# Placing the routed rows on GpSimd instead of VectorE in a kernel of two expert mixtures

### What does this kernel compute?

```python
N, D, E, F = 14336, 192, 8, 1024          # tokens, width, experts, hidden
x = attention(x)                           # 7-tap convolution, softmaxed weights per head
# mixture 1: one expert a token
e = argmax(x @ w_gate);  g = softmax(x @ w_gate)[e]
x = g * (relu(x @ w1[e]) @ w2[e])
# mixture 2: two experts a token, noisy gate
l = x @ w_gate2 + log1p(exp(x @ w_noise)) * noise
e1, e2 = top2(l);  s1, s2 = softmax(l[e1], l[e2])
out = s1 * expert(x, e1) + s2 * expert(x, e2)
```

### What does the change do?

Of routing, VectorE keeps finding and marking the experts, and the share's denominator and its reciprocal. ScalarE copies the ranks from PSUM to SBUF (`take_ranks`). GpSimd makes the weights and the positions itself in nine instructions ahead of each slot's sends, joined by a semaphore of its own. The marks, chosen experts, ranks, exponentials and shares become rings of eight. The expert's offset now goes into `chosen` (number times CAP), and the mark for an empty row is raised to fit. The fourth send waits for the next slot's marks instead of its positions.

```diff
-NO_EXPERT = float(1 << 15)
+NO_EXPERT = float(1 << 20)
...
                 def gap_exp(s):
                     act.wait_ge(r_gap_ready, s + 1)
-                    act.wait_ge(r_pos_ready, s)
-                    nc.scalar.activation(e2[:], dm[:], ACT.Exp).then_inc(r_exped, 1)
+                    act.wait_ge(row_free, s)
+                    nc.scalar.activation(e2[:, bass.ds(s % RING, 1), :].rearrange("p o a -> p (o a)"), dm[:], ACT.Exp).then_inc(r_exped, 1)
+
+                def take_ranks(s):
+                    act.wait_ge(r_rank_done, s + 1)
+                    act.wait_ge(row_free, s)
+                    nc.scalar.activation(ranks[:, bass.ds(s % RING, 1)].rearrange("p o a e -> p (o a e)"), bank[7][:, 0:SUBS * E],
+                                         ACT.Copy).then_inc(ranks_out, 1)
...
+                    if m == 0:
+                        take_ranks(s)
                     weigh_y(s)
...
                 def mark_two(s, link):
...
-                def place(s, link):
-
-                    dve.wait_ge(r_exped, s + 1)
-                    for a in range(SUBS):
-                        V.scalar_tensor_tensor(wt2[:, a, :], hot[:, 1, a, :], e2[:, a:a + 1], hot[:, 0, a, :], ALU.mult, ALU.add)
-                    link(V.tensor_scalar(den[:], e2[:], 1.0, 1e-9, ALU.add, ALU.add))
-                    dve.wait_ge(r_rank_done, s + 1)
-                    ranks = bank[7][:, 0:SUBS * E].rearrange("p (a e) -> p a e", a=SUBS)
-                    V.tensor_tensor(at[:], bc(ranks.unsqueeze(1), [P, 2, SUBS, E]), hot[:], ALU.mult)
-                    V.reciprocal(den[:], den[:])
+                    dve.wait_ge(r_rank_done, s)
                     link(V.tensor_tensor(count2[:, 0, :], count2[:, 1, :], both[:, 1, :], ALU.add))
                     dve.wait_ge(row_free, s)
                     r = bass.ds(s % RING, 1)
-                    V.reduce_sum(posf[:], at[:], AX.X)
-                    link(V.tensor_tensor(row[:, r, :, WEIGHTS:WEIGHTS + E].rearrange("p o a e -> p (o a) e"), wt2[:],
-                                         bc(den[:].unsqueeze(2), [P, SUBS, E]), ALU.mult))
-                    V.scalar_tensor_tensor(pos[:, r].rearrange("p o k a -> p (o k) a"), chosen[:], float(CAP), posf[:],
-                                           ALU.mult, ALU.add).then_inc(r_pos_ready, 1)
-                    dve.wait_ge(r_pos_ready, s + 1)
...
+                    V.tensor_tensor(count2[:, 1, :], count2[:, 0, :], both[:, 0, :], ALU.add).then_inc(r_mask_ready, 1)
+
+                def share_of(s, link):
+
+                    dve.wait_ge(r_exped, s + 1)
+                    r = bass.ds(s % RING, 1)
+                    link(V.tensor_scalar(den[:], e2[:, r].rearrange("p o a -> p (o a)"), 1.0, 1e-9, ALU.add, ALU.add))
+                    V.reciprocal(share[:, r].rearrange("p o a -> p (o a)"), den[:]).then_inc(share_ready, 1)
...
                 def second_ranks(s):
                     pe.wait_ge(r_mask_ready, s + 1)
-                    pe.wait_ge(r_pos_ready, s)
+                    pe.wait_ge(ranks_out, s)
...
             def store_rows(i, r):
 
                 s = i * RING + r
-                until(
-                    (y2_ready, s + 1),
-                    (r_pos_ready, s + 1),
-                )
+                until((ranks_out, s + 1))
+                G.tensor_tensor(at[:], bc(ranks[:, r].unsqueeze(1), [P, 2, SUBS, E]), hot[:, r], ALU.mult).then_inc(r_placed, 1)
+                until((share_ready, s + 1))
+                G.tensor_tensor(wt1[:], hot[:, r, 1], bc(e2[:, r].unsqueeze(2), [P, SUBS, E]), ALU.mult).then_inc(r_placed, 1)
+                until((r_placed, 9 * s + 2))
+                G.tensor_tensor(at4[:], at[:, :, :, 0:4], at[:, :, :, 4:8], ALU.add).then_inc(r_placed, 1)
+                G.tensor_tensor(wt2[:], wt1[:], hot[:, r, 0], ALU.add).then_inc(r_placed, 1)
+                until((r_placed, 9 * s + 4), (y2_ready, s + 1))
+                G.tensor_tensor(at2[:], at4[:, :, :, 0:2], at4[:, :, :, 2:4], ALU.add).then_inc(r_placed, 1)
+                G.tensor_tensor(row[:, r, :, WEIGHTS:WEIGHTS + E], wt2[:], bc(share[:, r].unsqueeze(2), [P, SUBS, E]),
+                                ALU.mult).then_inc(r_placed, 1)
+                until((r_placed, 9 * s + 5))
+                G.tensor_tensor(posf[:], at2[:, :, :, 0], at2[:, :, :, 1], ALU.add).then_inc(r_placed, 1)
+                until((r_placed, 9 * s + 7))
+                G.tensor_tensor(posf[:], posf[:], chosen[:, r], ALU.add).then_inc(r_placed, 1)
+                until((r_placed, 9 * s + 8))
+                G.tensor_copy(pos[:, r], posf[:]).then_inc(r_placed, 1)
+                until((r_placed, 9 * s + 9))
...
                         if (k, a) == (1, 1):
-                            until((r_pos_ready, s + 2))
+                            until((r_mask_ready, s + 2))
```

More of the change, by code:

```diff
@@ L199, in attention_and_two_mixtures @@
         top, top_at = sb("top", [P, SUBS, 8]), sb("top_at", [P, SUBS, 8], mybir.dt.uint32)
-        chosen = sb("chosen", [P, 2, SUBS])
-        hot, both = sb("hot", [P, 2, SUBS, E]), sb("both", [P, SUBS, E], bf16)
-        dm, e2, den = sb("dm", [P, SUBS]), sb("e2", [P, SUBS]), sb("den", [P, SUBS])
+        chosen = sb("chosen", [P, RING, 2, SUBS])
+        hot, both = sb("hot", [P, RING, 2, SUBS, E]), sb("both", [P, SUBS, E], bf16)
+        ranks = sb("ranks", [P, RING, SUBS, E])
+        e2, share = sb("e2", [P, RING, SUBS]), sb("share", [P, RING, SUBS])
+        dm, den = sb("dm", [P, SUBS]), sb("den", [P, SUBS])
         kept = sb("kept", [P, SUBS])
@@ L205, in attention_and_two_mixtures @@
         posf = sb("posf", [P, 2, SUBS])
+        wt1 = sb("wt1", [P, SUBS, E])
+        at4, at2 = sb("at4", [P, 2, SUBS, 4]), sb("at2", [P, 2, SUBS, 2])
         pos = sb("pos", [P, RING, 2, SUBS], i32)
@@ L252, in attention_and_two_mixtures @@
         r_exped, z_exped = sem("r_exped"), sem("z_exped")
-        r_mask_ready, r_gap_ready, r_rank_done, r_pos_ready = sem("r_mask_ready"), sem("r_gap_ready"), sem("r_rank_done"), sem("r_pos_ready")
+        r_mask_ready, r_gap_ready, r_rank_done, ranks_out = sem("r_mask_ready"), sem("r_gap_ready"), sem("r_rank_done"), sem("ranks_out")
+        share_ready, r_placed = sem("share_ready"), sem("r_placed")
         y2_ready, scattered2 = sem("y2_ready"), [sem(f"scattered2_{k}") for k in ("even", "odd")]
@@ L664, in _ @@
                     gap_exp(total)
+                    take_ranks(total)
         @block.vector
@@ L673, in _ @@
             link(V.memset(carry[:, :, 0:1], 0.0))
+            V.memset(both[:], 0.0)
             link(V.memset(count2[:], 0.0))
@@ L948, in place @@
                     r = bass.ds(s % RING, 1)
-                    V.reduce_sum(posf[:], at[:], AX.X)
-                    link(V.tensor_tensor(row[:, r, :, WEIGHTS:WEIGHTS + E].rearrange("p o a e -> p (o a) e"), wt2[:],
-                                         bc(den[:].unsqueeze(2), [P, SUBS, E]), ALU.mult))
-                    V.scalar_tensor_tensor(pos[:, r].rearrange("p o k a -> p (o k) a"), chosen[:], float(CAP), posf[:],
-                                           ALU.mult, ALU.add).then_inc(r_pos_ready, 1)
-                    dve.wait_ge(r_pos_ready, s + 1)
+                    now_chosen = chosen[:, r].rearrange("p o k a -> p (o k) a")
+                    now_hot = hot[:, r].rearrange("p o k a e -> p (o k) a e")
+                    link(V.scalar_tensor_tensor(now_chosen, top_at[:, :, 0:2].rearrange("p a k -> p k a"), float(CAP),
+                                                bc(kept[:].unsqueeze(1), [P, 2, SUBS]), ALU.mult, ALU.add))
+                    link(V.tensor_tensor(now_hot, bc(ecap[:].unsqueeze(1).unsqueeze(1), [P, 2, SUBS, E]),
+                                         bc(now_chosen.unsqueeze(3), [P, 2, SUBS, E]), ALU.is_equal))
+                    link(V.tensor_tensor(both[:], now_hot[:, 0], now_hot[:, 1], ALU.add))
+                    V.tensor_tensor(count2[:, 1, :], count2[:, 0, :], both[:, 0, :], ALU.add).then_inc(r_mask_ready, 1)
[4 more added lines that the diff above has]
+                    V.reciprocal(share[:, r].rearrange("p o a -> p (o a)"), den[:]).then_inc(share_ready, 1)
                 def route_last(s, link):
@@ L959, in route_last, with note_late @@
                     mark_two(s, link)
[L960 to L965, removed]
+                    share_of(s, link)
+                def note_late(s):
+                    dve.wait_ge(ranks_out, s + 1)
+                    V.tensor_scalar(late[:], ranks[0:1, bass.ds(s % RING, 1), 0, 0:1].rearrange("p o e -> p (o e)"), float(EARLY_ROWS[1] * SLOT), None, ALU.is_lt).then_inc(late_ready, 1)
+                STEPS = [9, 0][m]
                 def body(s, e, first, last):
@@ L992, in body @@
                     if m == 0:
-                        place(s, link)
+                        share_of(s, link)
                         if last:
-                            note_late()
+                            note_late(s)
```

(6 more changed lines are left out.)

### What did one profiled run look like?

One profiled execution on the slowest core, in us unless ns is written; L12 is line 12 of the kernel. 1 busy time (PEld: TensorE's weight loads), 2 busy tenths in 40 slices (PEclk: granted clock), 3 DMA queues, 4 the chain that ended last, 5 costly groups with the idle time before them and its releaser, 6 DMA issues.

```text
span 1895.2 us, 50027 instructions
## 1 busy us (share of the span) xinstructions
PE 1821.9 (96%) x13552; PEld 1765.4 (93%) x13552; DVE 1293.0 (68%) x3748; ACT 876.4 (46%) x1948; POOL 855.3 (45%) x1239
## 2 busy tenths in 40 slices
PE   8978999999999999699999999999999999999997
PEld 6648999999999999699999999999999999999997
DVE  5777888888888888755655655655655656656555
ACT  5554555555555555444444443443433434434443
POOL 4888655554444444433333333333333333333333
PEclk9989999999999999899999999999999999999999
DMA  8635544544444343544444444544544544544443
GB/s 289 229 115 149 131 123 118 135 100 120 112 105 118 93 124 86 137 68 50 77 67 50 81 64 51 93 50 51 93 52 51 93 51 54 90 51 74 70 51 40
DMA packets 503377, 178.02 MB, mean 94 GB/s; under 512 B 441383, under 2 KB 484791, under 8 KB 501047
## 3 DMA queue, kind: packets, MB, share of 16 engines
q1 hardware_dynamic: 452135, 118.55, 29.8%
q0 software_dynamic: 51072, 58.70, 17.0%
q10 hardware_dynamic: 144, 0.49, 0.1%
HBM read 102.10 MB, written 78.07 MB: 95 GB/s over the span
## 4 chain that ended last, share of the span: by engine, by line
PE 83%; DVE 6%; issue 5%; DMA 1%; ACT 1%; SPq 1%; DVEq 1%; ACTq 0%; POOL 0%; POOLq 0%
PE bank L1211 27%; PE bank L1212 12%; PE bank L1192 8%; PE bank L1196 8%; PE bank L1195 8%; PE bank L1193 8%; PE bank L1194 7%; PE bank L1063 2%; DVE h_l L905 2%; PE bank L1139 1%; DVE w1hs L705 1%; SPq L355 1%; DMA blocks<-rows_of_mixture 1%; ACT w1hs L465 1%; DVEq L273 0%
## 5 line engine op out<-in xcount | busy, mean ns | idle before, releaser
L1211 PE MATMUL bank<-w2hl,h_h 128*128 128x384 f32 (+1 forms) x2832 | 850.1, 364 | 25.7 <-DVE h_l L905 25.0
L1212 PE MATMUL bank<-w2hl,h_l 128*128 128x192 f32 (+1 forms) x2832 | 721.3, 255 | 0.0
L905 DVE SCALAR_TENSOR_TENSOR h_l<-bank,h_h 128x512 fp32r<-128x512 f32 x708 | 485.7, 687 | 122.4 <-ACT h_h L601 75.9
L601 ACT ACTIVATE h_h<-bank 128x512 fp32r<-128x512 f32 x708 | 423.3, 598 | 307.3 <-PE bank L1196 298.0
L1211 PEld LDWEIGHTS bank<-w2hl,h_h 128*128 128x128 f32 x2832 | 532.9, 188 | 33.9 <-DVE h_l L905 31.3
L1359 POOL DMA_INDIRECT out<-y,at_c x232 | 363.1, 1565 | 404.7 <-DVE y L900 350.6
L1212 PEld LDWEIGHTS bank<-w2hl,h_l 128*128 128x128 f32 x2832 | 542.1, 191 | 0.0
L1192 PE MATMUL bank<-x_hl,w1hs 128*128 128x256 f32 x1416 | 406.2, 287 | 17.2 <-DVE x_hl L875 17.0
L1195 PE MATMUL bank<-x_hl,w1hs 128*128 128x256 f32 x1416 | 401.7, 284 | 0.0
L1196 PE MATMUL bank<-x_hl,w1hs 128*128 128x256 f32 x1416 | 401.5, 284 | 0.0
L1193 PE MATMUL bank<-x_hl,w1ml 128*128 128x256 f32 x1416 | 400.4, 283 | 0.0
(11 more groups left out here) (197 smaller groups left out, 1487.7 us busy)
## 6 DMA issues: line engine op xcount, KB each, us to landing
blocks<-rows_of_mixture SPq DMA_DIRECT2D x716, 64.0 KB
raw<-in_w_of_both SPq DMA_DIRECT2D x18, 1024.0 KB, 5.5
raw<-in_w_of_both SPq DMA_DIRECT2D x18, 768.0 KB
out<-zeros SPq DMA_DIRECT2D x62, 192.0 KB, 9.5
x_in<-in_x SPq DMA_DIRECT2D x15, 768.0 KB, 5.2
raw<-in_moe_w_turned SPq DMA_DIRECT2D x8, 768.0 KB, 5.8
rows_of_mixture<-pad_rows SPq DMA_DIRECT2D x22, 208.0 KB, 2.1
rows_of_mixture<-x_in,pos POOLq DMA_INDIRECT x248
```

Source lines behind the costliest of these rows:

```text
L601: nc.scalar.activation(h_h[:, 2 * p:2 * p + 2, :].rearrange("p c t -> p (c t)"), bank[1 + p][:], ACT.Relu).then_inc(hh_ready[m], 1)
L905: V.scalar_tensor_tensor(h_l[:, 2 * p:2 * p + 2, :].rearrange("p c t -> p (c t)"), bank[1 + p][:], 0.0, h_h[:, 2 * p:2 * p + 2, :].rearran ...
L1211: T.matmul(dst, h_h[:, c, tok], both, start=(c == 0), stop=False)
L1212: last = T.matmul(bank[5 + a][:, 0:width], h_l[:, c, tok], w2hl[:, c, 0:width], start=False, stop=(c == F // P - 1))
```

### What were the times without the change?

| what | value |
|---|---|
| median of 3 runs | 1895.25 us (1894.18 to 1896.48) |
| the profiled execution's own time | 1896.91 us |
| its span in the trace | 1895.2 us |
| busy over the span: TensorE, VectorE, ScalarE, GpSimd | 1821.9, 1293.0, 876.4, 855.3 us |
| busy in 250 to 700 us (mixture 1): TensorE, VectorE, ScalarE, GpSimd | 432.27, 380.39, 236.69, 227.08 us |
| busy in 780 to 1895 us (mixture 2): the same four | 1092.96, 662.78, 469.28, 418.75 us |
| chain that ended last | TensorE 83%, VectorE 6%, issue 5% |

### What did the forecast say?

TensorE was taken to set the pace in the first mixture, waiting only for VectorE, with GpSimd's added work just fitting. Terms 9 + 3 + 2 = 14 us less gave 1881 us, 8 times in 10 between 1865 and 1908 us.

### What happened to the run time?

Change in run time: +7.2%.

| | before | after |
|---|---|---|
| median | 1895.17 us (1894.18 to 1896.48, 4 runs) | 2032.35 us (2028.23 to 2032.94, 4 runs) |
| ratio | 1 | 1.0719, 95% interval 1.0700 to 1.0737 |
| span of the profiled execution | 1895.2 us | 2030.8 us |
| busy: TensorE, VectorE, ScalarE, GpSimd | 1821.9, 1293.0, 876.4, 855.3 us | 1847.1, 1241.8, 891.1, 990.8 us |

The change made the kernel 137 us slower. VectorE lost 51 us of work and GpSimd took on 136 us.

A forecast was written before the change was run, and what follows sets the result against it.

The forecast's parts named there:

- That it just fits: GpSimd in the first mixture's slots: 5.2 us busy plus 4.5 us for nine instructions makes 9.7 of 10.2 us.
- The strongest way to the other side: GpSimd at 0.65 us an instruction falls 0.8 us behind per slot, 46 us due at second mixture: 1927 us; slower 0.30.
- The 12 us from VectorE's shorter work: TensorE's waits for VectorE in the first mixture: 9 us less of 17.7 us, and 3 us before and behind.
- The 2 us at the change of mixtures: Fourth send of the last but one store waits for a mask and the third send, going some 2 us sooner.

### Why was the prediction wrong?

**The main cause.** GpSimd became the engine that paces the first mixture. One store, the four sends of a slot, took it 11.4 us from end to end with the nine instructions and 7.9 us without, where TensorE needs 10.2 us a slot; and 62 stores have to be sent before the second mixture can get past its first slots. With the same nine instructions added as a load that nobody uses, the kernel before took 2035.3 us (a single run), as much as the change (2032.4 us). With GpSimd's three pauses (small memsets between the sends, 1.2 us each with the wait behind) taken out, the changed kernel took 1910.0 us: 122 us came back.

**That it just fits.** The prediction reckoned 5.2 us of GpSimd a slot, its busy time, and 4.5 us for the nine instructions: 9.7 of 10.2 us. This is the step that failed, by the first term. Busy time leaves out the 1.0 us that passes between each pause and the next send and the wait ahead of the first, so a store needed 7.9 us, not 5.2 us. (Those 5.2 us weren't the busy time of one store either: 48 stores were sent in the 44 slots, at 4.7 us busy each.) The second term, 0.5 us an instruction, was a guess without a row behind it, and too high: 3.5 us in all, namely 2.3 us for the instructions, 0.64 us because the first send now waits 0.85 us for the positions instead of 0.21 us, and 0.56 us because this send took 1.53 us in place of 0.97 us. Together 11.35 us.

**The strongest way to the other side**, which the prediction gave as its rival at 1927 us, had the right mechanism: GpSimd falls behind, the ring of eight places hides it, and it comes due at the change of mixtures. Its price was a third of the true one, 46 us, because it counted 0.8 us a slot: 11.0 us of GpSimd over a slot of 10.2 us. The stores took 9.39 us each on average before, since they begin late and catch up at 7.9 us a store; 61 times 11.57 less 9.39 us is 133 us. Nor did the ring hide all of it until the end: ScalarE waited 126.5 us and VectorE 58.2 us for free places, and what was left in the ring cost TensorE one wait of 64.7 us at the change of mixtures; in 860 to 890 us of it only GpSimd was busy.

**The 12 us from VectorE's shorter work**, which the prediction counted on as shorter waits of TensorE, did not come, even where GpSimd no longer paced: without the pauses the changed kernel took 1910.0 us, 15 us more than before, and leaving the pauses out of the kernel before changed nothing (1897.1 us, ratio 1.0002). VectorE lost its steps at a place where it then waits for ScalarE's part of y: without the pauses it had 51.6 us less to do over the span and waited 34.9 us longer for that part (372.5 in place of 337.6 us). At a change of weights TensorE waits for the fourth low half of the hidden layer. Ahead of that VectorE marks the chosen experts, and there the change put in one step (the running count's second addition) and one wait, and made operands indexed by the ring, all of which the prediction put at nothing: at one such change 0.73 us of marking became 1.37 us, and TensorE's wait of 0.76 us became 1.34 us. With that step moved back to its old place, still without pauses, the kernel took 1902.3 us, so 8 to 9 of the 15 us were this (7.7 us by the plain times; by the ratios, 1.0083 and 1.0034 to the kernel before measured beside each, 9 us). The remaining 6 us (ratio 1.0034, 1.0023 to 1.0044) weren't taken apart; the marking there still takes 0.96 us, and ScalarE has a copy more.

**The 2 us at the change of mixtures**, which the prediction expected because the fourth send of a store is released earlier, couldn't show: in the changed kernel no send waited for that release any more.

### What carries over to other kernels?

Before work is given to an engine that looks half idle, measure how long one round of its loop takes when nothing else holds it up, in a stretch where it is catching up; idle time between its own instructions is part of it, and a busy share hides it. Even while it paced the changed kernel, GpSimd was busy only 424.0 of the 709 us from 225 to 934 us. An engine that has caught up by a ring is not one with room: look at how it does over the whole phase, and at what waits for its last round. And taking work off an engine gained nothing here, because the work didn't lie ahead of what the bottleneck waits for; see what that engine does right after the work that is removed.

### What did the runs show of the hardware?

- **From a pause to the next send GpSimd is idle 1.00 us in the ring's loop and 0.30 us in the first phase**, where the numbers waited for are constants of the program. The loop works them out from its counter. The profile's chain shows only "issue" between them (0.54 and 0.16 us). With the pauses taken out, the sends of the same loop follow one another at 0.31 us, though they too wait for numbers worked out from the counter. So that arithmetic costs 0.7 us, if it does, only behind a pause; no run tried it by itself, and the cause stays open.
- **A send took 1.53 us when VectorE subtracted two SBUF tiles meanwhile, and 1.04 us when VectorE was idle.** Of the 58 first sends of a store from 225 to 900 us in the changed kernel, the 39 that had this subtraction beside them took 1.04 to 1.54 us, 1.52 us in the median, and the other 19 took 1.04 us each. The subtraction beside the send at 508.85 us in the changed kernel:

```profile
508.77 0.69 DVE L890 TENSOR_TENSOR x_hl<-turned,x_hl 128x512 fp32r<-128x512 f32 x1
```

  The same first send of a store in the stretch in which only GpSimd works:

```profile
882.20 1.04 POOL L1346 DMA_INDIRECT rows_of_mixture<-x_in,pos  x1 [0.85 <-POOL pos L1334]
```

  In the changed kernel without pauses an addition of 128x4 on GpSimd that mostly takes 0.20 us took 0.90 us beside another such subtraction of VectorE:

```profile
518.27 0.99 DVE L727 TENSOR_TENSOR w2hl<-raw,w2hl 128x768 fp32r<-128x768 f32 x1
...
518.42 0.90 POOL L1330 TENSOR_TENSOR posf<-at 128x4 f32<-128x4 f32 x1
```

  The Trainium skill, SBUF — State Buffer, section on the two separate sides, says that VectorE and GpSimd share one pair of SBUF ports, which one instruction holds whole while the other waits, and counts a VectorE instruction with two SBUF inputs among those that take it, against a GpSimd instruction that reads SBUF. The addition agrees: it ended 0.06 us after the subtraction. For the send the rows show that the two go together, not why; no run took the subtraction away.
- **VectorE stood idle without a named release ahead of the subtraction for the next weights of layer 2**: up to 1.6 us before, up to 4.1 us with placing put back on VectorE from ring-indexed operands. The cause stays open. The packets of the instruction queue went from 18 to 58 in that run, but the changed kernel had 51 and was idle there as in the kernel before (13.8 us in 9 times, at most 1.9 us, against 13.2 us), so the packets alone don't explain it.
- **The granted clock of TensorE was 0.50 while it stood still** at the change of mixtures, its lower level of 1.2 GHz; the matmuls of layer 1 after the wait took 0.41 us from 921.5 us on, and 0.28 us from 925.5 us on (granted clock 1.00 in 926 to 930 us, the upper level of 2.4 GHz). These slow ones lay ahead of the last send, and the part behind it was as long as before (1096.6 us against 1097.2 us).
